# Attention's turnings mixed among products of narrower weights

### What is the reference?

```python
# q, k, v: (2, 8, 768, 64) f32; proj: (64, 6)
q_bits = (np.einsum('bhsd,dk->bhsk', q, proj) > 0)     # k_bits likewise
q_bucket = np.sum(q_bits * 2 ** np.arange(6), axis=-1)  # k_bucket likewise
mask = q_bucket[:, :, :, None] == k_bucket[:, :, None, :]
scores = scale * np.matmul(q, k.transpose(0, 1, 3, 2))
scores = np.where(mask, scores, -1000000000.0)
attn = np.exp(scores - np.max(scores, axis=-1, keepdims=True))
attn = attn / (np.sum(attn, axis=-1, keepdims=True) + 1e-09)
x = np.matmul(attn, v)                                  # (1536, 512) after the heads are joined
# x -> top-1 of 8 experts (512 -> 1024 -> 512) -> feed-forward (512 -> 2048 -> 512)
```

### What does the change do?

The third that was two high and two low products of full width becomes two products of the high probabilities with all 128 weight columns and two of the low probabilities with the 64 columns of v's high part alone; the product of both low parts is left out. Features use 82 weight columns instead of 128. Where a step has both turnings and values, TensorE no longer does six turnings and then the values, but alternates them in a fixed order: in the first third of a half three turnings come together ahead of the first product, in the other two thirds each of the first three products stands behind a turning of its own, and the last three turnings follow, ahead of the last high product. If such a step has features, their three products each stand behind one of those last three turnings. The last wait on values that other engines make ready moves ahead of the turnings in those thirds.

```diff
--- before.py
+++ after.py
@@ -925,17 +925,21 @@
                 pe.matmul(p_ps, w_same[rows, int(side)], low[rows, 0, hd, cols], start=False, stop=True
                           ).then_inc(feat_made, 1)
 
-            def feats(kind, hf, pair, p_ps):
+            def feat_part(kind, hf, pair, no):
 
                 hi, lo = halves(kind[1])
                 side, made, split = (1, q_hi_done, q_lo_done) if kind == "fq" else (0, k_hi_done, k_lo_done)
-                cols = slice(hf * HALF, hf * HALF + HALF)
-                pe.wait_ge(pair_w_made, 4)
-                pe.wait_ge(made, split_no(hf, pair))
-                pe.matmul(p_ps, w_bits[:, side], hi[:, cols], start=True, stop=False)
-                pe.matmul(p_ps, w_bits2[:, side], hi[:, cols], start=False, stop=False)
-                pe.wait_ge(split, split_no(hf, pair))
-                pe.matmul(p_ps, w_bits[:, side], lo[:, cols], start=False, stop=True).then_inc(feat_made, 1)
+                cols, used = slice(hf * HALF, hf * HALF + HALF), slice(0, HD + FEATS)
+                dst = lane[0][0:HD + FEATS]
+                if no == 0:
+                    pe.wait_ge(pair_w_made, 4)
+                    pe.wait_ge(made, split_no(hf, pair))
+                    pe.matmul(dst, w_bits[:, side, used], hi[:, cols], start=True, stop=False)
+                if no == 1:
+                    pe.matmul(dst, w_bits2[:, side, used], hi[:, cols], start=False, stop=False)
+                if no == 2:
+                    pe.wait_ge(split, split_no(hf, pair))
+                    pe.matmul(dst, w_bits[:, side, used], lo[:, cols], start=False, stop=True).then_inc(feat_made, 1)
 
             def fold(half, p_ps):
 
@@ -989,7 +993,8 @@
                 elif pair == 0:
                     first_feats(kind, at, 1, bank[:, 4 + at, 0:HALF])
                 else:
-                    feats(kind, at, pair, p_ps)
+                    for no in range(3):
+                        feat_part(kind, at, pair, no)
 
             def scores(n):
                 j, s = divmod(n, 2 * QT)
@@ -1028,10 +1033,12 @@
                     mm = pe.matmul(dst[:, hf], bq[:, par, hd, qs], bk[:, par, hd, cols], start=False, stop=True)
                 mm.then_inc(score_made, 1)
 
-            def turn_probs(m):
-
-                pe.wait_ge(exp_done, m + 1)
-                for hf in range(2):
+            def turn_prob(m, kt):
+
+                hf, t = kt // HT, kt % HT
+                if kt == 0:
+                    pe.wait_ge(exp_done, m + 1)
+                if t == 0:
                     if m == 0:
                         pe.wait_ge(cst_in, 16)
                         pe.wait_ge(feat_done, 4)
@@ -1039,32 +1046,75 @@
                         pe.wait_ge(p_raw_done, raw_no(m - 1) + 1)
                     else:
                         pe.wait_ge(pt_ready, dve_lows(m - 1, hf))
-                    for t in range(HT):
-                        kt = hf * HT + t
-                        mm = pe.transpose(lane[1 + hf][:, t * P:t * P + P],
-                                          probs[:, m % 3, kt * P:kt * P + P], C["ident"])
+                mm = pe.transpose(lane[1 + hf][:, t * P:t * P + P], probs[:, m % 3, kt * P:kt * P + P], C["ident"])
+                if t == HT - 1:
                     mm.then_inc(pt_made, 1)
 
-            def values(m):
+            def turn_probs(m, kts=range(QT)):
+                for kt in kts:
+                    turn_prob(m, kt)
+
+            def values_ready(m):
 
                 half, third = m // 3, m % 3
-                head, buf = half // 2, half % 2
                 if third == 0:
                     pe.wait_ge(pt_ready, dve_lows(3 * half + 2, 0))
                     if half:
                         pe.wait_ge(ot_ready, half)
                     else:
                         pe.wait_ge(feat_done, first_no("fq", 1, 1) + 1)
-                    pe.wait_ge(v_split_done, head + 1)
+                    pe.wait_ge(v_split_done, half // 2 + 1)
                 if third == 1:
                     pe.wait_ge(pt_ready, dve_lows(3 * half + 2, 1))
                     pe.wait_ge(pool_ready, 2 * half + 2)
-                for kt in (2 * third, 2 * third + 1):
-                    pe.matmul(o_ps, v_split[:, head % 2, kt, :], pt_hi[:, buf, kt, :],
-                              start=(kt == 0), stop=False)
-                    mm = pe.matmul(o_ps, v_split[:, head % 2, kt, :], pt_lo[:, buf, kt, :],
-                                   start=False, stop=(kt == QT - 1))
-                mm.then_inc(av_done, 1)
+
+            def value_high(m, at):
+
+                half, kt = m // 3, 2 * (m % 3) + at
+                mm = pe.matmul(o_ps, v_split[:, half // 2 % 2, kt, :], pt_hi[:, half % 2, kt, :],
+                               start=(kt == 0), stop=(kt == QT - 1))
+                if at:
+                    mm.then_inc(av_done, 1)
+
+            def value_low(m, at):
+
+                half, kt = m // 3, 2 * (m % 3) + at
+                pe.matmul(o_ps[TOP], v_split[:, half // 2 % 2, kt, 0:HD], pt_lo[:, half % 2, kt, :],
+                          start=False, stop=False)
+
+            def values(m):
+
+                values_ready(m)
+                value_high(m, 0)
+                value_low(m, 0)
+                value_low(m, 1)
+                value_high(m, 1)
+
+            def mixed(m, v, unit):
+
+                if v % 3 == 0:
+                    turn_probs(m, range(HT))
+                    values_ready(v)
+                    value_high(v, 0)
+                    turn_prob(m, 3)
+                    value_low(v, 0)
+                    turn_prob(m, 4)
+                    value_low(v, 1)
+                    turn_prob(m, 5)
+                    value_high(v, 1)
+                    return
+                values_ready(v)
+                turn_prob(m, 0)
+                value_low(v, 0)
+                turn_prob(m, 1)
+                value_low(v, 1)
+                turn_prob(m, 2)
+                value_high(v, 0)
+                for no in range(3):
+                    turn_prob(m, HT + no)
+                    if unit:
+                        feat_part(*unit, no)
+                value_high(v, 1)
 
             def keep_warm(count, b):
 
@@ -1085,16 +1135,28 @@
                     keep_warm(WARM[4], 5)
                 if n == STEPS + 1:
                     first_up(0, (0, 1))
-                if 0 <= n - 2 < STEPS:
+                both = 0 <= n - 2 < STEPS and 0 <= n - 5 < STEPS
+                between = units_at(n)[0] if both and units_at(n) and units_at(n)[0][0][0] == "f" else None
+                if between and (between[0] == "fold" or between[2] == 0 or (n - 5) % 3 == 0):
+                    between = None
+                if between:
+                    wait_unit(held)
+                    for no, made in enumerate((COUNT_STEP, RANK_STEP, INDEX_STEP)):
+                        if n == made + 1:
+                            pe.wait_ge(early_read, no + 1)
+                    held = between
+                if both:
+                    mixed(n - 2, n - 5, between)
+                elif 0 <= n - 2 < STEPS:
                     turn_probs(n - 2)
                 if n == STEPS + 2:
                     first_up(0, (2, 3))
-                if 0 <= n - 5 < STEPS:
+                if not both and 0 <= n - 5 < STEPS:
                     values(n - 5)
                 if n == STEPS + QT - 1:
                     first_up(1, (0, 1))
                 for unit in units_at(n):
-                    if unit[0] in ("q", "k"):
+                    if unit[0] in ("q", "k") or between:
                         continue
                     if unit[2] == 0 and unit[0] == "fq":
                         wait_unit(("fk", unit[1], 0))
```

### Where does the old version spend its time?

The page is one execution under the profiler, slowest core; times in us unless marked ns, Lnnn a source line. Parts: engine busy times, 40 slices in busy tenths (PEclk is TensorE's granted clock), DMA queues, the critical chain, the costliest instruction groups (busy, mean ns, idle before and its releaser), DMA issues.

```text
span 681.0 us, 12009 instructions
## 1 busy us (share of the span) xinstructions
PE 673.2 (99%) x3917; PEld 598.6 (88%) x3918; DVE 456.1 (67%) x967; ACT 348.7 (51%) x697; POOL 262.1 (38%) x357
## 2 busy tenths in 40 slices
PE   8999999999999999999999999999999999999998
PEld 4899999999999999989988988888888888888886
DVE  7988888889998889414411226666676666766664
ACT  6788888888888892214411134333433333433332
POOL 6789787877889971312015101400025000000000
PEclk9999999999999999999999999999999999999999
DMA  6776685765545601891013028100012000010001
GB/s 208 190 211 176 187 256 145 251 167 174 130 117 148 219 20 33 312 329 33 30 62 108 15 69 268 35 0 0 0 47 77 0 0 0 11 52 0 0 1 62
DMA packets 43985, 70.55 MB, mean 104 GB/s; under 512 B 4268, under 2 KB 21420, under 8 KB 43940
## 3 DMA queue, kind: packets, MB, share of 16 engines
q1 hardware_dynamic: 38932, 57.40, 28.3%
q0 software_dynamic: 2560, 8.39, 3.9%
q10 hardware_dynamic: 2448, 4.20, 1.6%
HBM read 34.60 MB, written 17.30 MB: 76 GB/s over the span
## 4 chain that ended last, share of the span: by engine, by line
PE 89%; DVE 3%; DMA 2%; SPq 2%; POOL 2%; ACT 1%; issue 1%; ACTq 0%; DVEq 0%; POOLq 0%
PE bank L1044 7%; PE bank L1342 6%; PE bank L1344 6%; PE bank L1343 6%; PE bank L1354 6%; PE bank L1356 6%; PE bank L1355 6%; PE bank L1027 4%; PE bank L1063 4%; PE bank L1065 4%; PE bank L1028 4%; PE bank L1283 3%; PE bank L1287 3%; PE bank L1285 3%; PE bank L1181 3%; PE bank L1180 3%
## 5 line engine op out<-in xcount | busy, mean ns | idle before, releaser
L1452 ACT ACTIVATE probs<-bank,raffine 128x768 f32<-128x768 f32 x96 | 95.3, 993 | 32.8 <-DVE raffine L1740 32.5
L1732 DVE TENSOR_REDUCE bank<-bank 128x1 f32<-128x768 f32 x96 | 92.5, 963 | 11.5 <-PE bank L1028 9.0
L1044 PE MATMUL bank<-cst,probs 128*128 128x128 f32 x576 | 80.7, 274 | 0.8 <-DVE pt_lo L1748 0.5
L1601 ACT ACTIVATE wi_hi<-ff_raw 128x512 fp32r (+1 forms) x48 | 30.4, 632 | 91.4 <-PE bank L1344 91.4
L1748 DVE TENSOR_TENSOR pt_lo<-bank,pt_hi 128x384 fp32r<-128x384 f32 x128 | 70.3, 550 | 7.2 <-ACT pt_hi L1469 5.7
L1044 PEld LDWEIGHTS bank<-cst,probs 128*128 128x128 f32 x576 | 67.6, 140 | 8.0 <-DVE pt_lo L1748 2.2
L1342 PE MATMUL bank<-x_hi,wi_hi 128*128 128x512 f32 (+1 forms) x192 | 74.4, 387 | 0.0
L1343 PE MATMUL bank<-x_lo,wi_hi 128*128 128x512 f32 (+1 forms) x192 | 73.9, 385 | 0.0
L1344 PE MATMUL bank<-x_hi,wi_lo 128*128 128x512 f32 (+1 forms) x192 | 73.9, 385 | 0.0
L2033 DVE SCALAR_TENSOR_TENSOR ht_lo<-bank,ht_hi 128x512 fp32r<-128x512 f32 x28 | 19.0, 689 | 81.7 <-ACT ht_hi L1543 81.7
L1063 PE MATMUL bank<-pt_hi,v_split 128*128 128x384 f32 x192 | 72.8, 379 | 0.0
(11 more groups left out here) (337 smaller groups left out, 1649.4 us busy)
## 6 DMA issues: line engine op xcount, KB each, us to landing
stacks<-nat SPq DMA_DIRECT2D x84, 192.0 KB, 3.9
y_slots<-zeros SPq DMA_DIRECT2D x14, 512.0 KB, 3.8
w_raw<-in_moe_w SPq DMA_DIRECT2D x6, 1024.0 KB, 9.3
ff_raw<-in_moe_w_in SPq DMA_DIRECT2D x8, 512.0 KB, 7.1
ff_raw<-in_moe_w_out SPq DMA_DIRECT2D x4, 1024.0 KB, 10.1
y_slots<-y_sb ACTq DMA_DIRECT2D x14, 256.0 KB, 2.0
v_raw<-in_v SPq DMA_DIRECT2D x16, 192.0 KB, 4.5
x_rows<-x_out SPq DMA_DIRECT2D x8, 384.0 KB, 3.4
```

Of the source, the lines that this page charges most:

```text
L1044: mm = pe.transpose(lane[1 + hf][:, t * P:t * P + P], probs[:, m % 3, kt * P:kt * P + P], C["ident"])
L1452: act.activation(probs[:, m % 3, :].rearrange("p (a c) -> p a c", a=2), s_ps[m % 2], ACT.Exp, bias=raffine[:, col, 1:2], scale=raffine[:, ...
L1732: dve.tensor_reduce(rmin_ps[n % 2], s_ps[n % 2], AX.XY, ALU.min).then_inc(rmin_done, 1)
```

### What were the times without the change?

| what | value |
|---|---|
| time, median of 3 runs | 684.92 us (683.44 to 686.95) |
| span of the profiled execution | 681.0 us |
| TensorE (PE) busy | 673.2 us, 99% |
| weight loads (PEld) busy | 598.6 us, 88% |
| VectorE (DVE) busy | 456.1 us, 67% |
| ScalarE (ACT) busy | 348.7 us, 51% |
| GpSimd (POOL) busy | 262.1 us, 38% |
| turnings, L1044 | 576, 80.7 us |
| values, L1063 and L1065 | 192 and 192, 72.8 and 64.5 us |
| granted TensorE clock | full in every slice |

### What did the forecast say?

TensorE was taken to bound attention, and again what follows it; 5.2 us from feature steps plus 6.7 from the others made 11.9 us, a little over half arriving, so 678.5 us was predicted, range 672.5 to 688.

### What happened to the run time?

The edit cost 1.1% of the run time.

The changed kernel takes 691.23 us (median of 5 runs, 690.97 to 693.61) against 684.92 us before (5 runs, 682.77 to 686.95). The ratio on record is 1.0107, with a 95% interval of 1.0087 to 1.0127: 1.1% slower, where a gain was forecast. It isn't the quotient of the two medians, which is 1.0092, or 6.3 us.

A forecast was written before the change was run, and what follows sets the result against it.

The forecast's parts named there:

- That TensorE is the limit in attention, with VectorE close behind: Attention, 150 to 198 us: TensorE busy 47.96 of 48.00 us, so shorter TensorE steps shorten attention until VectorE, at 92%, limits.
- That a turning costs 0.11 us, 0.67 for six: Each attention step: its six turnings cost TensorE 0.57 + 0.10 = 0.67 us, or 0.11 for each turning.
- That most of this 0.11 is an exposed weight load: Turnings: 128 columns stream in about 0.055 us, the rest is exposed load; a 64-column product behind makes it about 0.06.
- That the first product behind the turnings showed a further 0.10 us of exposed load: First values product behind six turnings: the second starts only at 154.65, counted as 0.10 us more, one exposed load per step.
- 5.2 us saved in the feature steps and 6.7 in the others, 11.9 together, a little over half arriving: Attention steps on TensorE: 26 with features save 0.20 us each, 67 without save 0.10; a little over half arrives.
- That the spread turnings release their banks later and that TensorE asks earlier for what it needs: Attention steps: banks of spread turnings come free later, ready values are wanted earlier; a reason only part of the gain arrives.
- The other side: Attention steps: changes between turning and product cost TensorE something; 0.1 us lost per step gives about 694 us; slower, chance 0.18.

### Why was the prediction wrong?

The kernel became 1.1% slower, not 1% faster. The main cause of the measured outcome: the alternation saves TensorE nothing, and it makes turnings wait for VectorE in two places. With the wait for the unit of the step before put back behind the turnings, the kernel took 687.45 us, a ratio of 1.0059 to before instead of 1.0107. With the six turnings of the last thirds together again as well, so that the turnings behind them find their banks free in time, it took 684.91 us, a ratio of 1.0016.

**That TensorE is the limit in attention, with VectorE close behind.** Right: 47.96 and 43.96 us busy of 48.00 in the stretch from 150 to 198 us. But that left TensorE just as exposed to a wait as it left it able to gain, and only the gain was worked out.

**That a turning costs 0.11 us, 0.67 for six.** Right in size. Six turnings and four products take 1.36 us both in a row and alternated, where nothing waits.

**That most of this 0.11 is an exposed weight load.** This is the step that failed: half of a turning's time was to vanish under a long product or with a narrower load, and nothing of it did. It was inferred: 128 columns would stream in 0.055 us at the pace of the reduced-precision products, a turning takes twice that, so the rest was called load. The 0.055 belongs to another number format, for turnings stream plain f32. Three measurements speak against the load. Turning and product together took 0.285 us with 64, 82 and 128 weight columns alike. With narrow weights alone in the old order the kernel took 685.27 us against 683.50. And with an extra turning of 64 weight columns ahead of each turning, every turning still took 0.11 us, with short loads beside it and with long ones, and the kernel took 739.84 us where an exposed load would have given 716. By the Trainium skill, "TensorE: Matmul & The Clock Gate", section "LDWEIGHTS (loading the stationary operand)", a load takes time in proportion to its columns; worked out from its figure that is an estimate of 53 ns for 64 and 107 for 128. The records here agree only in that fewer columns take less, 0.15 us and 0.19 on average for products with 64 and 128 weight columns, not in the proportion. And a load of 64 columns instead of 128 made no turning shorter, which leaves open only a part of the load that doesn't depend on its columns. The kernel before gave a hint of this, though no proof: the weight load of a turning is recorded with 140 ns and that of a product with 189, the longer one, and yet products of 256 streamed columns hide such loads at 0.12 us apart. These are the rows, from the kernel before's weight loads grouped by form, 60 to 240 us (busy us, mean ns):

```profile
L1044 PEld LDWEIGHTS bank<-cst,probs 128*128 128x128 f32 x438 | 51.8, 140 | 4.5 <-DVE pt_lo L1748 1.3
L1063 PEld LDWEIGHTS bank<-pt_hi,v_split 128*128 128x128 f32 x146 | 27.6, 189 | 0.0
```

**That the first product behind the turnings showed a further 0.10 us of exposed load.** Wrong in the same way. Behind six turnings the first product starts after 0.57 us in the record and the second 0.27 us later, 0.10 more than products otherwise take. But the first product's start is recorded only 0.03 us after that of the last turning, which takes 0.11: the product's 0.175 begin 0.08 later than drawn. The 0.57 and the 0.10 together are six times 0.11 and nothing else.

**5.2 us saved in the feature steps and 6.7 in the others, 11.9 together, a little over half arriving.** The sum was zero. With the moved wait put back, a feature step took 1.875 us (median of 24) from its first turning to the next scores, alternated, as it had taken with the turnings in a row; 0.20 less was forecast. With both waits taken out and two thirds of the steps still alternated, the kernel took 684.91 us against 683.50: no gain of any size was left.

**That the spread turnings release their banks later and that TensorE asks earlier for what it needs.** Right as a mechanism, and priced only as a discount on the gain. The two waits that came of it were 6.2 of the 7.3 us of the outcome, though one of them is not a wait that the prediction named. With products between them, the third turning starts two products, 0.35 us, later (151.99 instead of 151.64 in a step that begins its turnings at 151.42), so ScalarE and VectorE begin later on the parts that free the two banks, and in the step behind every last third (28 of 28) the first turning waits for VectorE, which costs some 0.03 us, and the fourth for VectorE's next part, at some 0.12. Together that is the 2.9 us that came back with the turnings of the last thirds in a row. The wait for the unit of the step before was moved from behind the values to ahead of the turnings. Behind a fold it is a wait for VectorE's normalising, and it held TensorE in 23 of 24 such feature steps, at some 0.11 us; two early feature steps waited longer, 0.9 us together. With it put back, 3.3 us came back. This wait stood in the diff and not in the prediction, which spoke of the wait for ready values alone.

**The other side.** The prediction's way to a slower kernel, a cost at each change between turning and product, with 694 us, came near the measured 691.23 by luck and by a wrong mechanism: alternated steps take TensorE what grouped ones do, 1.875 us in both kinds of feature step. The 1.1 us that are left with both waits out (ratio 1.0016, 1.0003 to 1.0029) stay open.

### What carries over to other kernels?

Before hiding an operation's load, show that the load sets its pace: compare its distance from start to start behind long and short loads, or add one superfluous operation with a narrower load and see what it costs. When the limiting engine's work is reordered, list every wait that moves ahead with it and when its releaser ends in the old trace; here what was waited for had ended 75 ns after that point in the old trace, and the wait became a stall in 23 of 24 steps. Spreading the producer of a bank over other work delays its consumers by all that lies between, and this comes back at the next use of the bank. A wait that costs nothing in the old trace, as that of the fourth turning, may have no slack left.

### What did the runs show of the hardware?

A transposition of a 128x128 f32 tile on TensorE took 0.11 us at the full granted clock, behind loads of 64 as of 128 columns, and behind or ahead of other products. That is near the time that 256 columns of a reduced-precision product take (0.12). Whether its streamed columns or something fixed sets it was not tried with fewer streamed columns. The products of a fold, which stream 72 columns of plain f32 against 128 weight columns, start 0.11 us apart as well (median 112 ns of 160), so a column count alone doesn't give the time.

TensorE's busy share hides waits of a few tenths of a microsecond: with 9.7 us of waits ahead of turnings' loads from 60 to 240 us, its record still showed 179.06 of 180.00 us busy, and 179.64 before. The waits stood in the rows of the weight loads.

The view of waits named a releaser for one of the two kinds and "issue" for the other (4.6 us, 26 times); the second went from 26 to 4 when the turnings of the last third came together, and in 28 of 28 steps the load had come within 0.15 us of the end of VectorE's part, so it was a true wait for another engine's result. The fourth turning's idle load, 0.13 us a step, was under what the view lists and cost more.
